# Sixteen attention heads and two expert layers in one kernel: another owner and order for the bits, a wait ahead of GpSimd's sums, another order of the first two heads

**Profile.** One profiled execution on the slowest core, in us unless ns is written; L12 is line 12 of the kernel. 1 busy time (PEld: TensorE's weight loads), 2 busy tenths in 40 slices (PEclk: granted clock), 3 DMA queues, 4 the chain that ended last, 5 costly groups with the idle time before them and its releaser, 6 DMA issues.

```text
span 631.6 us, 8469 instructions
## 1 busy us (share of the span) xinstructions
PE 604.7 (96%) x3202; PEld 466.0 (74%) x3202; DVE 360.9 (57%) x563; ACT 289.4 (46%) x415; POOL 243.4 (39%) x180
## 2 busy tenths in 40 slices
PE   7799999999998999999999999999999979999996
PEld 6555655655665556888888888888888869999995
DVE  7666777776676622464422656538854355666561
ACT  3455667676677655444434333343322413333430
POOL 6366678887978893080020200000000545211121
PEclk9999999999999999999999999999999989999999
DMA  6222344452532303620043000026555259998000
GB/s 170 77 68 69 66 130 105 113 150 52 163 86 50 69 26 134 192 100 2 0 150 133 1 1 1 17 111 221 200 184 164 86 193 384 390 338 309 16 12 26
DMA packets 36904, 75.16 MB, mean 119 GB/s; under 512 B 9244, under 2 KB 11292, under 8 KB 36864
## 3 DMA queue, kind: packets, MB, share of 16 engines
q1 hardware_dynamic: 34704, 69.47, 34.7%
q0 software_dynamic: 1280, 3.65, 1.6%
q10 hardware_dynamic: 880, 1.50, 0.8%
HBM read 59.27 MB, written 8.44 MB: 107 GB/s over the span
## 4 chain that ended last, share of the span: by engine, by line
PE 87%; DVE 4%; issue 2%; ACT 2%; ACTq 2%; DMA 2%; POOL 0%; SPq 0%; POOLq 0%; DVEq 0%
PE banks L1369 21%; PE banks L1377 21%; PE banks L1514 9%; PE banks L1323 8%; PE banks L1535 7%; PE banks L1310 5%; PE banks L1286 5%; PE banks L1311 4%; PE banks L1334 2%; PE banks L1271 2%; ACTq L735 2%; DVE q_lo_hi_T L918 2%; ACT probs L744 1%; DVE bits L935 1%; PE banks L1341 1%
## 5 line engine op out<-in xcount | busy, mean ns | idle before, releaser
L1369 PE MATMUL banks<-x_hi,w_split 128*128 128x512 f32 x384 | 126.4, 390 | 0.9 <-ACT probs L744 0.9
L580 POOL TENSOR_TENSOR probs_sum<-probs_sum,probs 128x768 f32<-128x768 f32 x64 | 112.6, 1760 | 27.1 <-ACT probs L744 21.4
L1377 PE MATMUL banks<-w_split,g_hi 128*128 128x512 f32 x384 | 118.7, 390 | 0.0
L1107 DVE SCALAR_TENSOR_TENSOR g<-g,banks 128x512 f32<-128x512 f32 x48 | 33.0, 687 | 133.5 <-ACT g L848 133.5
L744 ACT ACTIVATE probs<-banks 128x768 f32<-128x768 f32 x96 | 77.3, 808 | 67.4 <-PE banks L1311 46.8
L944 DVE TENSOR_REDUCE row_max_pad<-banks 128x1 f32<-128x768 f32 x96 | 89.7, 951 | 27.7 <-PE banks L1286 25.8
L845 ACT ACTIVATE g<-banks 128x512 f32<-128x512 f32 x48 | 28.7, 598 | 157.0 <-PE banks L1369 156.9
L1369 PEld LDWEIGHTS banks<-x_hi,w_split 128*128 128x128 f32 x384 | 72.1, 188 | 17.5 <-ACT probs L744 1.2
L1377 PEld LDWEIGHTS banks<-w_split,g_hi 128*128 128x128 f32 x384 | 71.7, 188 | 14.7
L1310 PE MATMUL banks<-q_lo_hi_T,k_hi_lo_T 128*128 128x384 f32 x192 | 70.3, 366 | 7.6 <-DVE row_max_pad L944 6.6
L1377 PE MATMUL banks<-w_split,g_lo 128*128 128x512 f32 x192 | 74.7, 389 | 0.0
(11 more groups left out here) (162 smaller groups left out, 883.2 us busy)
## 6 DMA issues: line engine op xcount, KB each, us to landing
expert_w<-in_moe_w SPq DMA_DIRECT2D x32, 1024.0 KB, 6.9
w_raw<-in_w_tiles SPq DMA_DIRECT2D x16, 512.0 KB, 5.3
qk_T<-in_qk_t SPq DMA_DIRECT2D x14, 384.0 KB, 4.7
v_nat<-in_v SPq DMA_DIRECT2D x16, 192.0 KB, 3.4
k_hi_lo_T<-q_hi_rows_T SPq DMA_DIRECT2D x16, 192.0 KB, 2.5
k_hi_lo_T<-q_lo_hi_T SPq DMA_DIRECT2D x16, 192.0 KB, 2.9
rden_rows<-den_rows SPq DMA_DIRECT2D x16, 192.0 KB, 3.6
out<-y SPq DMA_DIRECT2D x6, 512.0 KB, 3.0
```

The lines of the kernel that those rows point to most:

```text
L580: pool.tensor_tensor(total, before_it, part, ALU.add).then_inc(s_["sum_step"], 1)
L1107: dve.scalar_tensor_tensor(gb[:, g % 2, :], gb[:, g % 2, :], -1.0, banks[:, g % 2, 0:BN], ALU.add, ALU.max).then_inc(s_["g_ready"], 1)
L1369: mm = pe.matmul(banks[:, g % 2, 0:BN], w, x, start=(c == 0 and i == 0), stop=(c == KC - 1 and i == 2))
L1377: mm = pe.matmul(banks[:, 2 + t, :], g, W[:, j, part, :], start=(j == 0 and i == 0), stop=(j == FT - 1 and i == 2))
```

**Old kernel.**

| what | value |
|---|---|
| time, median of 3 runs | 634.61 us (634.24 to 636.96) |
| the profiled execution: its own time, and the span of its records | 633.74 us, 631.6 us |
| busy share PE / DVE / ACT / POOL | 96% / 57% / 46% / 39% |
| POOL busy from 130 to 210 us, in two stretches of 40 us | 34.70 us, 33.28 us |
| granted TensorE clock, 26:28, 28:30, 30:32, 32:34 us | 1.00, 0.78, 0.50, 0.87 |
| granted TensorE clock, 514:516, 516:518, 518:524, 524:526 us | 1.00, 0.81, 0.50, 0.99 |
| the chain in the first head, 24.04 to 28.27 us | issue 0.84, DVE bits 0.66 and 0.68, low rows 0.96, row maximum 0.97 |
| TensorE's 64 products of the first expert's first layer; of each later expert | 9.85 us; 7.14 us |
| the last records: VectorE's last result at 625.96 us, the last scatter issued at 627.81 us | 0.76 us, 0.68 us |

**Task.**

```python
# attention: batch 2, 8 heads, S 768, D 64; proj is 64 x 6
q_bits = (einsum('bhsd,dk->bhsk', q, proj) > 0); k_bits likewise
q_bucket, k_bucket = bits weighted by powers of two
scores = where(q_bucket[:, :, :, None] == k_bucket[:, :, None, :], q @ k^T / sqrt(D), -1e9)
attn = exp(scores - scores.max(-1)); attn /= attn.sum(-1) + 1e-09
x = (attn @ v) as 1536 tokens x 512
# first feed-forward: d_ff 2048, ELU between w_in and w_out
x = elu(x @ w_in) @ w_out
# second: 8 experts of 512 x 1024 x 512; tokens with x @ w_skip > 0 get their best expert
e_idx = argmax(x @ w_gate); gate_w = softmax(x @ w_gate)[e_idx]
out = x; out[do_compute] = x + gate_w * (relu(x @ w1[e]) @ w2[e])
```

**Modification.** GpSimd waits, from the second head on, for the low rows two heads ahead before it begins its sums. The bits' DMAs go from ScalarE's queue to SyncE's, from two staging tiles in turn. The first head no longer contains the bits, rounding and low rows of head 2; these come before it (GpSimd makes those low rows too), and the units of the first two heads have another order, with fewer unit products there. At the routing there are 13 unit products in place of 8, and 4 more after the first gathered rows are transposed. VectorE and SyncE read the number of further steps before they wait for the last scatters, not after.

```diff
--- before.py
+++ after.py
@@ -65,22 +65,25 @@
         ("MAX", 1, 3), ("SCORES", 0, 3), ("SCORES", 0, 4), ("MAX", 1, 4), ("MAX", 1, 5),
         ("DEN", -1, 0), ("PV", 0, 0), ("PV", 0, 1), ("PV", 0, 2), ("BITS", 3, 0),
         ("MAX_T", 1, 0), ("SCORES", 0, 5)]
-FIRST_HEAD = [("SCORES", 0, 0), ("SCORES", 0, 1), ("MAX", 1, 0), ("BITS", 2, 0), ("SCORES", 0, 2), ("MAX", 1, 1),
-              ("MAX", 1, 2)] + HEAD[9:]
+FIRST_HEAD = [("SCORES", 0, 0), ("SCORES", 0, 1), ("SCORES", 0, 2), ("SCORES", 0, 3),
+              ("MAX", 1, 0), ("MAX", 1, 1), ("MAX", 1, 2), ("SCORES", 0, 4), ("MAX", 1, 3), ("MAX", 1, 4), ("MAX", 1, 5),
+              ("BITS", 3, 0), ("PV", 0, 0), ("PV", 0, 1),
+              ("MAX_T", 1, 0), ("SCORES", 0, 5)]
+SECOND_HEAD = HEAD[:6] + [("PV", -1, 2)] + HEAD[6:]
 
 
 def units_of(h):
 
-    return [(kind, h + ahead, i) for kind, ahead, i in (HEAD if h else FIRST_HEAD) if 0 <= h + ahead < HEADS]
-
-
-FIRST_UNITS = [("BITS", 0, 0), ("MAX", 0, 0), ("MAX", 0, 1), ("BITS", 1, 0)] + [("MAX", 0, t) for t in range(2, QT)] + \
-              [("MAX_T", 0, 0)]
-
-IDLE_WORK = {("BITS", 0, 0): 10, ("MAX", 0, 0): 5}
+    order = FIRST_HEAD if h == 0 else SECOND_HEAD if h == 1 else HEAD
+    return [(kind, h + ahead, i) for kind, ahead, i in order if 0 <= h + ahead < HEADS]
+
+
+FIRST_UNITS = [("BITS", 0, 0), ("MAX", 0, 0), ("MAX", 0, 1), ("MAX", 0, 2), ("BITS", 1, 0), ("MAX", 0, 3),
+               ("MAX", 0, 4), ("MAX", 0, 5), ("MAX_T", 0, 0), ("BITS", 2, 0)]
+
+IDLE_WORK = {("BITS", 0, 0): 10, ("MAX", 0, 0): 8}
 IDLE_WORK.update({("MAX", 0, t): 2 for t in range(1, QT)})
-IDLE_WORK["MAX_T", 0, 0] = 9
-IDLE_WORK["SCORES", 0, 0] = 6
+IDLE_WORK["MAX_T", 0, 0] = 5
 
 
 PSUM_ORDER = [x for x in FIRST_UNITS + sum([units_of(_h) for _h in range(HEADS)], [])
@@ -116,7 +119,7 @@
         free_at = place["at"]
 
         qk_T = [sb(f"qk_T{u}", [P, S], F32)[0] for u in range(3)]
-        stage = sb("bits", [P, S], F32)[0]
+        stage = [sb(f"bits{u}", [P, S], F32)[0] for u in range(2)]
         attn_end = place["at"]
 
         place["at"] = W_at + EARLY * W_TILE
@@ -278,7 +281,7 @@
 
         def low_made(h):
 
-            return (s_["first_low"], h + 1) if h < 2 else (s_["lo_done"], h - 1)
+            return (s_["first_low"], h + 1) if h < 3 else (s_["lo_done"], h - 2)
 
         def high_of(h):
 
@@ -327,6 +330,8 @@
 
             if value > 0:
                 eng.wait_ge(s_[name], value)
+
+        all_scattered = [(signal, 16 * EXPERTS // 2) for signal in scattered]
 
         FURTHER = ["onehot", "next", "slots", "info", "token", "rows", "scatter1", "scatter2", "scatter_rows",
                    "gate1", "gate2", "transposed", "x_T", "up", "relu0", "relu1", "down", "result"]
@@ -336,14 +341,19 @@
             eng.wait_ge(s_["o_step"], c * len(FURTHER) + i)
             pool_settled(eng)
 
-        def over_further(eng, body):
+        def over_further(eng, body, finished=()):
+
 
             eng.wait_ge(s_["ctrl_ready"], 1)
             n = eng.value_load(ctrl[0:1, 0:1], min_val=0, max_val=CHUNKS)
             with eng.If(n > 0):
+                for signal, count in finished:
+                    eng.wait_ge(signal, count)
                 with eng.Fori(0, CHUNKS) as c:
                     with eng.If(n > c):
                         body(c)
+            for signal, count in finished:
+                eng.wait_ge(signal, count)
 
         block = ctx.enter_context(nc.Block())
 
@@ -379,6 +389,16 @@
                 i = h % 3
                 sp.wait_ge(*low_made(h))
                 sp.dma_start(ka[i][D:P, :].bitcast(F32), qa[i][D:P, :].bitcast(F32)).then_inc(k_lo_copied[i], 16)
+
+            def copy_bits(h):
+
+                i = h % 3
+                sp.wait_ge(s_["bits_done"], h)
+                sp.wait_ge(*low_made(h))
+                sp.wait_ge(*copied(k_hi_copied, h))
+                for dst, row in ((qb[i], 0), (kb[i], K_BITS)):
+                    sp.dma_start(dst[BIT_ROW:BIT_ROW + 2 * BITS, :].bitcast(F32), stage[h % 2][row:row + 2 * BITS, :])\
+                        .then_inc(bits_copied[i], 16)
 
             def load_den(pair):
                 sp.wait_ge(s_["den_ready"], 2 * pair + 2)
@@ -413,23 +433,30 @@
             copy_k_hi(1)
             load_v(1)
             copy_k_lo(1)
+            copy_k_hi(2)
+            copy_k_lo(2)
+            load_qk(3)
             with nc.allow_non_contiguous_dma(reason="small"):
                 sp.dma_start(w_ge[:, :, 0:EXPERTS], w_gate.rearrange("(c p) e -> p c e", p=P))\
                     .then_inc(s_["gates_loaded"], 16)
                 sp.dma_start(w_ge[:, :, EXPERTS:EXPERTS + 1], w_skip.rearrange("(c p e) -> p c e", p=P, e=1))\
                     .then_inc(s_["gates_loaded"], 16)
+            copy_bits(1)
+            copy_bits(2)
+            load_v(2)
 
             for h in range(HEADS):
-                if h + 3 < HEADS:
+                if h and h + 3 < HEADS:
                     load_qk(h + 3)
                 if h % 2 and h >= 3:
                     load_den(h // 2 - 1)
-                if h + 2 < HEADS:
+                if h and h + 2 < HEADS:
                     copy_k_hi(h + 2)
                     copy_k_lo(h + 2)
+                    copy_bits(h + 2)
                 if h % 2 and h >= 3:
                     store_rden(h // 2 - 1)
-                if h + 2 < HEADS:
+                if h and h + 2 < HEADS:
                     load_v(h + 2)
                 if h % 2 and h >= 3:
                     load_rden(h // 2 - 1)
@@ -503,9 +530,6 @@
                 sp.wait_ge(s_["y_half"], 2 * (e - 3))
                 load_expert(e, 2)
                 load_expert(e, 3)
-            for i in range(2):
-                sp.wait_ge(scattered[i], 16 * EXPERTS // 2)
-
             w1_v = w1.rearrange("e (c p) f -> e p c f", p=P)
             w2_v = w2.rearrange("e (j p) n -> e p j n", p=P)
 
@@ -515,7 +539,7 @@
                 sp.dma_start(w1_sb[:, 0, :, :], w1_v[bass.ds(e, 1)].squeeze(0)).then_inc(s_["o_weights"], 16)
                 sp.dma_start(w2_sb[:, 0, :, :], w2_v[bass.ds(e, 1)].squeeze(0)).then_inc(s_["o_weights"], 16)
 
-            over_further(sp, further)
+            over_further(sp, further, all_scattered)
 
 
         @block.gpsimd
@@ -558,7 +582,7 @@
             pool.wait_ge(s_["hi_done"], 1)
             pool.tensor_scalar(qb[0][0:D, :], high_of(0)[0:D, :].bitcast(F32), 1.0, 1.0, ALU.mult, ALU.mult)\
                 .then_inc(s_["first_rows"], 1)
-            for h in range(2):
+            for h in range(3):
                 pool.wait_ge(s_["hi_done"], h + 1)
                 pool.tensor_tensor(qa[h][:, :], qk_T[h][:, :], high_of(h)[:, :].bitcast(F32), ALU.subtract)\
                     .then_inc(s_["first_low"], 1)
@@ -612,6 +636,9 @@
                     low.then_inc(s_["x_ready"], 1)
 
             for h in range(HEADS):
+
+                if h and h + 2 < HEADS:
+                    pool.wait_ge(*low_made(h + 2))
                 add_probs(h, 1)
                 add_probs(h, 2)
                 if h % 2 == 0 and h >= 4:
@@ -725,16 +752,6 @@
                 act.wait_ge(*copied(k_lo_copied, h))
                 act.activation(qa[h % 3][D:P, :], qk_T[h % 3][0:D, :], ACT.Copy).then_inc(s_["q_rows_done"], 1)
 
-            def copy_bits(h):
-
-                i = h % 3
-                act.wait_ge(s_["bits_done"], h)
-                act.wait_ge(*low_made(h))
-                act.wait_ge(*copied(k_hi_copied, h))
-                for dst, row in ((qb[i], 0), (kb[i], K_BITS)):
-                    act.dma_start(dst[BIT_ROW:BIT_ROW + 2 * BITS, :].bitcast(F32), stage[row:row + 2 * BITS, :])\
-                        .then_inc(bits_copied[i], 16)
-
             def exponential(n):
 
                 act.wait_ge(s_["st_done"], n + 1)
@@ -787,24 +804,25 @@
             k_rows(0)
             round_qk(1)
             k_rows(1)
+            round_qk(2)
             q_rows(0)
+            k_rows(2)
             q_rows(1)
-            copy_bits(1)
+            q_rows(2)
 
             for h in range(HEADS):
                 n, b = QT * h, h + 2
+                ahead = h and b < HEADS
                 exponential(n)
-                if b < HEADS:
+                if ahead:
                     round_qk(b)
                 exponential(n + 1)
-                if b < HEADS:
+                if ahead:
                     k_rows(b)
                 exponential(n + 2)
                 if h:
                     eps_term(h - 1)
                     outputs(h - 1, 0)
-                if b < HEADS:
-                    copy_bits(b)
                 exponential(n + 3)
                 if h:
                     outputs(h - 1, 1)
@@ -928,11 +946,11 @@
             def bits(h):
 
                 dve.wait_ge(s_["pj_done"], h + 1)
-                if h >= 2:
-                    dve.wait_ge(*bits_there(h - 1))
+                if h >= 3:
+                    dve.wait_ge(*bits_there(h - 2))
                 for b in range(2):
```

(16 more changed lines are left out.)

**Effect.** Run time went down by 3.6%.

| kernel | median, us | runs | profiled execution, its span |
|---|---|---|---|
| before | 634.42 | 633.92 to 636.96 | 633.74, 631.6 |
| changed | 612.04 | 611.72 to 612.55 | 612.08, 610.2 |

The ratio is 0.964, with a 95% interval of 0.9614 to 0.9667: 22.4 us less. The spans of the profiled executions differ by 21.4 us. Landmarks in the two traces say where they went; each is the start of the work named. The first one is TensorE's transposition of the maxima (MAX_T), once per head.

A forecast was written before the change was run, and what follows sets the result against it. The prediction took the order of TensorE's units, held up twice per head, to decide in the attention heads; 11 + 3 + 2.2 + 0.5 = 16.7 us off 634.6 gave 618 us, 8 times in 10 between 611 and 626.

The forecast's parts named there:

- the heads: Attention heads: 13.85 us falls to about 12.8, 1.05 us a head over some 12 heads, 12.6 us, counted as 11.
- the start: First head: loses TensorE's 4.2 us wait for bits, low rows and a maximum, and the half clock; counted as 3 us.
- that discount: Attention heads: 12.6 us counted as 11, since GpSimd, 83% busy, may lag where it also normalises and splits weights.
- either hold alone would bring little: Attention heads: low rows' and ScalarE's DMA-issue waits end almost together in the same place, so either alone would give little.
- The half clock: First head: the half clock behind TensorE's 4.2 us wait goes too; no separate size, within the 3 us counted.
- The routing: First expert's 64 products, 9.85 us against 7.14 later: added products mostly hold the clock, 2.7 us, counted as 2.2.
- The end: End of kernel: reading the count before the last scatter lands hides about 0.5 us.
- The slower case: Attention heads: GpSimd's late sums make exponentials or denominators wait, 14.3 us a head, about 641 us; slower given 0.04.

The follow-up runs named there:

- the heads' part alone: Kernel before plus two staging tiles, the bits' DMAs in SyncE's queue and GpSimd's wait; old start, routing and end: 621.49 us, ratio 0.98.

**Why the prediction was right, and where its sum fell short.**

The prediction said 618 us, from 611 to 626; the kernel took 612.04 against 634.42 before. The places where it put the gain were right, and the sum of 16.7 us fell 5.7 short of the measured 22.4, because its two large terms, the heads and the start, were too small.

**The main cause of the gain is that two holds of TensorE in every attention head are gone.** VectorE's low rows had taken 2.34 us beside GpSimd's sums, and TensorE's scores waited for the row maximum behind them; ScalarE had issued two DMAs of about 0.74 us ahead of an exponential that freed a score buffer. With both removed a head takes 12.74 us in place of 13.85 or 13.42. Put on the kernel before by themselves, the two staging tiles, SyncE's queue and GpSimd's wait gave 621.49 against 634.57 us: 13.1 of the 22.4 us. The prediction reckoned 12.8 us a head from the late heads (12.11 us) and one bits product (0.65 us), which was right to 0.1 us. It counted 1.05 us for each of 12 heads, 12.6 us in all. In the trace of the heads' part alone thirteen heads gain, ten of them 1.1 to 1.3 us and three 0.6 to 0.7, 13.3 us in all. The prediction then took 1.6 off for fear that GpSimd would lag; TensorE waited for no sum, so that discount was its error in the heads.

**That either hold alone would bring little was too strong.** With GpSimd's wait taken away the kernel took 622.25 us and 13.54 us a head; with the bits' DMAs back with ScalarE 623.25 us and 13.42 us a head; with both undone 627.23 us. Each single removal thus brings 4 to 5 us, and the pair 15. The prediction had both waits end in the same place, and they do not: the low rows hold the fifth score tile, ScalarE's issue the last maxima some 1.5 us later. After the first hold the second costs 0.3 us a head, by itself 0.7; so each hides about half of the other, and together they bring more than the sum of the two.

**VectorE and GpSimd exclude each other for a whole instruction.** In the kernel without the wait a sum ran from 101.27 to 103.08 us, and the low rows, begun at 101.56, ended 0.81 us after it, nearly the 0.96 us that they take by themselves; the next sum, begun before they had ended, was 0.53 us longer. The distance was 0.81 or 0.82 us in all 13 heads. With the sums split into halves and no wait at all, that distance stayed at 0.81 to 0.85 us, and the low rows took a median of 1.52 us in place of 2.34 and the kernel 612.95 us in place of 622.25. The Trainium skill, "SBUF — State Buffer", section "SBUF: two separate sides", says that the port pair these engines share is "an **exclusive lock**, not a bandwidth split", held for a whole instruction, also against a VectorE operation with two SBUF inputs; the traces agree, by these numbers.

**ScalarE's queue.** The two issues cost ScalarE 0.73 and 0.74 us in front of the exponential, and SyncE, which computes nothing, hides them; with the DMAs back with ScalarE a head took 0.68 us longer. The Trainium skill, "Trainium Kernel Development and Optimization", section "Key Constraints", says that issuing DMAs from several engines saves only the sequencer's issue time. The trace agrees: it was that issue time which stood ahead of the exponential.

**The start was mis-sized: 3 us predicted, 5.5 measured up to MAX_T of head 1** (34.33 to 28.81 us), of which 0.65 us is a PV unit (probabilities times v) moved into the next head; MAX_T is TensorE's transposition of a head's maxima. The prediction set a delay against the 4.2 us that TensorE had waited in the first head, since the bits of head 1 now stand behind a load in SyncE's queue. Their two DMAs were issued at 18.62 and 19.58 us in place of 17.60 and 18.96, and it cost nothing, since four score tiles kept TensorE at work until 22.53 us. ScalarE's part, not named for the start, is 1.15 us: with the DMAs back there MAX_T of head 1 came at 29.96 in place of 28.81 us. The half clock, which the prediction named without a price, is gone as well (0.78, 0.50 and 0.87 from 28 to 34 us before, 1.00 after); 12 PV products that took 2.98 us in it take 1.94 elsewhere, a loss of 1.04 us in that group alone. The new order of the first two heads is worth little: 612.89 us with the old one against 612.00, within the scatter of the runs.

**The routing was about right.** 2.2 us predicted, 2.8 in the two traces, and 1.7 us in timed runs (613.73 us with the old unit products, 612.00 with 13 of them). The first expert's 64 products took 9.85 us while the granted clock was at 0.50 (1.2 GHz) for most of them, and take 7.38 us at 1.00 (2.4 GHz). By the medians, thirteen products alone (612.00 us), or eight and four behind the transposes (612.32 us), do as well as both.

**The end** gave 0.4 us in the traces, 0.5 predicted; it was not tried by itself.

**The slower case did not come.** The prediction feared 641 us if GpSimd's sums, all begun behind the low rows, came too late; it took GpSimd as 83% busy, the lower of its two stretches (the other is 87%). The sums do begin behind them and still end in time: GpSimd waited 21.6 us in all for the low rows, 13 times, and TensorE waited for no sum.

**What to carry to other kernels.**

When the chain of waits goes through one engine in one period and through another in the next, price the two as a pair: work out the period from TensorE's own products (here from heads without the side work) and remove both. Look for periods in which one of them happens to be absent, for they price the other (here heads of 13.44 beside heads of 13.85 us, in the kernel before). Where VectorE and GpSimd both work from SBUF, read the overlap line by line: start and end of one against the other tell an exclusion, and a wait that orders them, or shorter GpSimd instructions, gives the time back. A new order of a start that leaves TensorE idle can lose more by the clock than it gains: one such order left gaps of 1.7 and 1.1 us, ran at half clock for some 6 us and took 615.83 us against 612.04. Fitting the unit products to it may help, which was not tried.

**What the runs showed of the hardware that was not expected.**

Splitting each sum of GpSimd in two (1.01 and 0.86 us in place of 1.69 to 1.82) was nearly as good as a wait that keeps the sums behind the low rows: 612.95 against 612.04 us, though low rows still took 1.52 us at the median. And a fall of the granted clock at the routing cost less when TensorE was given products behind the gather: with 8 ahead and 4 behind, the clock was 0.50 from 496 to 502 us and the first expert's products ended at 509.15 us; with 8 and none, it stayed near 0.50 until 506 us and they ended at 510.55; with no fall, at 507.72.
